# The first of eight experts taken out of the loop, and 24 transposes placed between its products

## The chip, the cores and the metric

The kernel runs on one core of one Trainium2 chip. Its time is the device time of that core in microseconds (us). The engines named here are PE (TensorE, matrix products), ACT (ScalarE), DVE (VectorE), POOL (GpSimd) and SP (SyncE, which starts most transfers). PEld is TensorE's weight load, which overlaps PE. PEldq is the sequencer that feeds both.

## The reference

Three parts follow one another. An attention over 8 heads of 768 tokens, in which a query sees only the keys of its hash bucket. A mixture of 8 experts, each token going to one of them. A dense layer with a Mish activation.

```python
x = attn_out.transpose(0, 2, 1, 3).reshape(768, 512)
expert_idx = np.argmax(x @ w_gate, axis=1)          # one expert for each token
for i in range(N):                                  # at most `capacity` tokens an expert
    if counts[e] < capacity:
        disp[e, counts[e]] = x[i]
h = np.maximum(np.einsum('ecd,edf->ecf', disp, w1), 0.0)    # 512 -> 1024
y = np.einsum('ecf,efd->ecd', h, w2)                        # 1024 -> 512
out[i] = gate_w[i] * y[expert_idx[i], pos[i]]
...
h = x @ w_in; sp = log1p(exp(h)); out = (h * tanh(sp)) @ w_out   # 512 -> 2048 -> 512
```

N is 768 tokens, D is 512, E is 8 experts, F is 1024, and the capacity is 192.

## The kernel before

**From tokens to slots.** The change lies in the expert part. Tokens are sorted by expert: each gets a slot, and one expert's tokens then lie side by side. The scaled rows `xg` (128 tokens x 512 features, six tiles) are scattered by slot into a buffer `rows` in device memory by POOL (L452), and one transfer on SP's queue reads all of them back into `xg` in slot order (L384, semaphore `back`). The experts need them with the features on the partitions, in `xs` (4 groups of 128 features, 768 slots). The first 192 slots don't take this way: PE multiplies `xg` by a one-hot matrix (L675), ACT and DVE copy the result from PSUM to `xs` (L922, L1196), and so the first expert can run before the read back has landed. For the experts behind it PE transposes the rows read back, 24 blocks of 128 x 128 (L736), ACT and DVE copy them to `xs` in six pieces (L956, L959, L1230, L1233).

**One expert.** `window(W)` of PE first computes the hidden layer: 8 chunks of 128, each a sum over 4 feature groups (L696), into PSUM banks 0 to 3, two chunks a bank. ACT and DVE apply the ReLU and copy to `hs` (L937, L1211). Then the second product (L712) in two halves of 256 output features: the first into banks 4 and 5, the second into banks 6 and 7. ACT copies each half to `yh`, DVE puts what that rounding lost into `yl` (L944, L1217). W is the number of token columns: the count of the expert, read from memory into a register by `load_bounds` (L285), picks one of three bodies, 128, 144 or 192 columns wide.

**What sets the order.** Every engine runs its own program in the order written, and waits on semaphores. PE, ACT and DVE each have a loop over the 8 experts. A block at the end of the loop body (`pe.If(e < 1)`, L729) is taken for the first expert alone: PE waits there for `back` and for the copies of the first expert's output (`ya`, `yd`), transposes into banks 4, 5, 0, 1, 2, 3, raising `xt` after each bank, and waits until all six copies are done (`xa`, `xd`, L739 and L740) before it goes to the second expert. DVE also takes the token numbers `toki` from the rows read back (L1235).

SP has its own loop. It starts the next expert's first weights (`wa`, L352) when half of the hidden layer, and then all of it, is done (`Hw`); the second weights (`wb`, L356) when the first half of the second product is done (`Yc`) and then the second (`Yw`). Behind these stand waits for `xt` 6 and `tokw`, and the loads of a piece of the dense layer's weights (L361, L362). POOL waits for `xt` 6 and `tokw` too before it prepares these weights (L460 to L466).

Of the kernel before, what the change touches and what calls it, by code (L numbers as in the profile page):

```python
# [27 lines left out]
ALU = mybir.AluOpType  # L28
ACT = mybir.ActivationFunctionType
AX = mybir.AxisListType  # L30

P = 128
# [38 lines left out]
def attention_moe_mish(nc, kt, qt, vt, first, proj1, projs, foldw, w1, w2, w_in, w_out, cf, cb, out,  # L71
                       f32_at, b16_at, capacity):
    NPAIR, _, T = kt.shape
# [24 lines left out]
    with ExitStack() as ctx:  # L98
# [16 lines left out]
        def c32(name):  # L115
            return cfs[:, f32_at[name][0]:f32_at[name][1]]
# [360 lines left out]
        def _(pe):  # L477
# [189 lines left out]
                last = mm(ps[:, 1, 0:E], c16("ones"), oh[:, t, :], start=(t == 0), stop=(t == NT - 1))  # L667
            last.then_inc(s["gpos"], 1)
            keep_clock(16)
            pe.addr_align(256, offset=0, max_nops=4)  # L670
            for t in range(NT):
                pe.wait_ge(s["hotr"], t + 1)
                pe.wait_ge(s["xgd"] if t % 2 else s["xga"], t // 2 + 1)
# [8 lines left out]
            pe.wait_ge(s["bnd"], 1)  # L682


            with pe.Fori(0, E) as e:
                st, n_e = load_bounds(pe, e)

                def window(W):
                    pe.wait_ge(s["zy"], 1)
                    pe.wait_ge(s["Ha"], 2 + 2 * e)  # L690
                    pe.wait_ge(s["Hd"], 2 + 2 * e)
                    for fc in range(KF):
                        if fc % (KF // 2) == 0:
                            pe.wait_ge(s[f"wa{2 * fc // KF}"], 16 * (e + 1))
                        for kd in range(KD):
                            last = mm(ps[:, fc // 2, (fc % 2) * WIDE:(fc % 2) * WIDE + W],  # L696
                                      wa[:, 2 * fc // KF, kd, P * (fc % (KF // 2)):P * (fc % (KF // 2)) + P],
                                      xs[:, kd, bass.ds(st, W)],
                                      start=(kd == 0), stop=(kd == KD - 1), skip_group_check=True)
                        if fc % 2:  # L700
                            last.then_inc(s["Hw"], 1)
                    for half in range(2):
                        pe.wait_ge(s["ya"], 2 * e + half + 1)
                        pe.wait_ge(s["yd"], 2 * e + half + 1)
                        pe.wait_ge(s[f"wb{half}"], 16 * (e + 1))
                        for fc in range(KF):
                            if half == 0 and fc % 4 == 0:
                                pe.wait_ge(s["Ha"], 2 + 2 * e + fc // 4 + 1)
                            elif half == 0 and fc % 4 == 2:
                                pe.wait_ge(s["Hd"], 2 + 2 * e + fc // 4 + 1)  # L710
                            for k in range(KD // 2):
                                last = mm(ps[:, 4 + half * KD // 2 + k, 0:W], wb[:, half, fc, P * k:P * k + P],  # L712
                                          hs[:, fc, 0:W], start=(fc == 0), stop=(fc == KF - 1))
                        last.then_inc(s[("Yc", "Yw")[half]], 1)

                pe.br_cond(n_e < NARROW + 1, "pe_narrow", "pe_more")
                with nc.body("pe_more", valid_engines=[pe.engine]):
                    pe.br_cond(n_e < MIDDLE + 1, "pe_middle", "pe_wide")
                with nc.body("pe_middle", valid_engines=[pe.engine]):
                    window(MIDDLE)  # L720
                    pe.br("pe_window_done")
                with nc.body("pe_narrow", valid_engines=[pe.engine]):
                    window(NARROW)
                    pe.br("pe_window_done")
                with nc.body("pe_wide", valid_engines=[pe.engine]):
                    window(WIDE)
                    pe.br("pe_window_done")
                nc.switch_bb("pe_window_done")
                with pe.If(e < 1):  # L729
                    pe.wait_ge(s["back"], 16)  # L730
                    pe.wait_ge(s["ya"], 3)
                    pe.wait_ge(s["yd"], 3)
                    for b in (4, 5, 0, 1, 2, 3):
                        for i in range(4):
                            kd, t = (2 * (b - 4) + i // 2, 4 + i % 2) if b > 3 else (b, i)
                            last = mm(ps[:, b, P * i:P * i + P], xg[:, t, P * kd:P * kd + P], c32("ident"),  # L736
                                      is_transpose=True, start=True, stop=True)
                        last.then_inc(s["xt"], 1)
                    pe.wait_ge(s["xa"], 3)  # L739
                    pe.wait_ge(s["xd"], 3)  # L740


            pe.wait_ge(s["ya"], 2 * E + 2)
# [61 lines left out]
        def _(act):  # L805
# [125 lines left out]
            with act.Fori(0, E) as e:  # L931
                st, n_e = load_bounds(act, e)

                def window(W):
                    for b in (0, 2):
                        act.wait_ge(s["Hw"], 4 * e + b + 1)
                        av(hs[:, 2 * b:2 * b + 2, 0:W],  # L937
                           ps[:, b, 0:2 * WIDE].rearrange("p (a c) -> p a c", a=2)[:, :, 0:W],
                           ACT.Relu).then_inc(s["Ha"], 1)
                    for half in range(2):  # L940
                        ks = slice(half * KD // 2, (half + 1) * KD // 2)
                        act.wait_ge(s[("Yc", "Yw")[half]], e + 1)
                        act.wait_ge(s["yd"], 2 * e + half + 1)
                        av(yh[:, ks, bass.ds(st, W)], ps[:, 4:8, 0:W][:, ks, :], ACT.Copy).then_inc(s["ya"], 1)  # L944
                with act.If(n_e > NARROW):
                    with act.If(n_e > MIDDLE):
                        window(WIDE)
                    with act.Else():
                        window(MIDDLE)
                with act.Else():  # L950
                    window(NARROW)
                with act.If(e < 1):
                    for n, b in enumerate((4, 0, 2)):
                        act.wait_ge(s["xt"], 2 * n + 1)
                        if b == 4:
                            av(xs[:, 0:2, P * 4:T], ps[:, 4, :].rearrange("p (k c) -> p k c", k=2),  # L956
                               ACT.Copy).then_inc(s["xa"], 1)
                        else:
                            av(xs[:, b, 0:P * 4], ps[:, b, :], ACT.Copy).then_inc(s["xa"], 1)  # L959


            def split_in(f):
# [61 lines left out]
        def _(dve):  # L1024
# [180 lines left out]
            with dve.Fori(0, E) as e:  # L1205
                st, n_e = load_bounds(dve, e)

                def window(W):
                    for b in (1, 3):
                        dve.wait_ge(s["Hw"], 4 * e + b + 1)  # L1210
                        V.tensor_scalar(hs[:, 2 * b:2 * b + 2, 0:W],  # L1211
                                        ps[:, b, 0:2 * WIDE].rearrange("p (a c) -> p a c", a=2)[:, :, 0:W],
                                        0.0, None, ALU.max).then_inc(s["Hd"], 1)
                    for half in range(2):
                        ks = slice(half * KD // 2, (half + 1) * KD // 2)
                        dve.wait_ge(s["ya"], 2 * e + half + 3)
                        V.tensor_tensor(yl[:, ks, bass.ds(st, W)], ps[:, 4:8, 0:W][:, ks, :],  # L1217
                                        yh[:, ks, bass.ds(st, W)], ALU.subtract).then_inc(s["yd"], 1)
                with dve.If(n_e > NARROW):
                    with dve.If(n_e > MIDDLE):  # L1220
                        window(WIDE)
                    with dve.Else():
                        window(MIDDLE)
                with dve.Else():
                    window(NARROW)
                with dve.If(e < 1):
                    for n, b in enumerate((5, 1, 3)):
                        dve.wait_ge(s["xt"], 2 * n + 2)
                        if b == 5:
                            V.tensor_copy(xs[:, 2:4, P * 4:T],  # L1230
                                          ps[:, 5, :].rearrange("p (k c) -> p k c", k=2)).then_inc(s["xd"], 1)
                        else:
                            V.tensor_copy(xs[:, b, 0:P * 4], ps[:, b, :]).then_inc(s["xd"], 1)  # L1233
                    dve.wait_ge(s["back"], 16)
                    V.tensor_copy(toki[:, :], xg[:, :, DM]).then_inc(s["tokw"], 1)  # L1235


            dve.wait_ge(s["yd"], 2 * E + 2)
# [104 lines left out]
```

## Time and profile before

| | us |
|---|---|
| median of 3 runs | 426.9 (426.35 to 428.11) |
| the profiled execution | 426.21 |
| its span, first to last instruction | 424.4 |
| the first expert, first product to the end of the second | 158.5 to 173.0 |
| the loop over all experts on PE | 158.5 to 283.9 |

The span is what the profile's rows cover; the execution's own time is 1.8 us longer. Times in rows count from the start of the span. A PE product of float32 operands shows up as two records for each instruction of the program, a transpose as one. "Idle before" in a row is the time in which its engine stood still, and behind the arrow stands what ended it; "issue" means nothing that the profile shows.

### The profile page before, as it was taken

To read this page: it belongs to the slowest core of one execution; us is meant where nothing else is said; L and a number is where in the kernel's file an instruction comes from. 1 tells how busy PE (TensorE), PEld (TensorE's weight loads), DVE (VectorE), ACT (ScalarE), POOL (GpSimd) and SP (SyncE) were. 2 spreads that over 40 slices of the span, in tenths; PEclk is the share of its full clock that TensorE was granted. 3 is DMA by queue.
4 is the path that set the end of the run, shared out by engine and by line. 5 is a ranking of instruction groups with operands and counts; after the bars stand their busy time and mean duration, and the time that the engine had idled before them with its cause. 6 is when DMAs were issued, how large, how long until landed. Compare 5 with 4: busy or idle time off the path is not lost.

```text
span 424.4 us, 7214 instructions
## 1 busy us (share of the span) xinstructions
PE 403.6 (95%) x2665; PEld 370.1 (87%) x2666; DVE 250.0 (59%) x431; ACT 200.3 (47%) x388; POOL 81.0 (19%) x77
## 2 busy tenths in 40 slices
PE   8888999999999899799999999989999999999995
PEld 3577898898998589799999999989899899989984
DVE  4878889989998530201111011117999998777761
ACT  6868969959787120201011101105767664554441
POOL 1810320320500050391633600000000000000005
PEclk9999999999999999999999999999999999999999
DMA  8855913964300246958899999900000000000003
GB/s 301 257 106 161 236 28 103 299 132 117 158 2 2 73 172 242 381 188 338 301 345 353 353 363 351 377 25 2 0 2 0 2 1 2 1 0 2 0 2 148
DMA packets 15451, 62.85 MB, mean 148 GB/s; under 512 B 2112, under 2 KB 2752, under 8 KB 11328
## 3 DMA queue, kind: packets, MB, share of 16 engines
q1 hardware_dynamic: 14032, 58.51, 40.9%
q0 software_dynamic: 960, 3.15, 1.9%
q10 hardware_dynamic: 432, 0.83, 0.6%
q8 instruction: 17, 0.28, 0.3%
q14 instruction: 10, 0.08, 0.1%
HBM read 49.89 MB, written 3.15 MB: 125 GB/s over the span
## 4 chain that ended last, share of the span: by engine, by line
PE 82%; DVE 9%; ACT 5%; issue 2%; DMA 1%; POOL 0%; ACTq 0%; DVEq 0%
PE ps L784 15%; PE ps L696 14%; PE ps L712 14%; PE ps L758 13%; PE ps L642 6%; PE ps L615 6%; PE ps L531 6%; DVE ptl L1126 2%; PE ps L599 2%; DVE nmax L1080 2%; PE ps L675 2%; PE ps L494 2%; PE ps L540 1%; ACT prob L869 1%; ACT pth L907 1%
## 5 line engine op out<-in xcount | busy, mean ns | idle before, releaser
L696 PE MATMUL ps<-xs,ring 128*128 x512 | 61.6, 282 | 4.2 <-issue 2.9
L696 PEld LDWEIGHTS ps<-xs,ring 128*128 128x128 f32 x512 | 60.1, 196 | 5.8 <-issue 5.7
L712 PE MATMUL ps<-hs,ring 128*128 128x128 f32 (+1 forms) x512 | 59.2, 276 | 0.0
L712 PEld LDWEIGHTS ps<-hs,ring 128*128 128x128 f32 x512 | 58.5, 192 | 0.0
L907 ACT ACTIVATE pth<-ps 128x384 fp32r<-128x384 f32 x96 | 42.1, 495 | 20.1 <-PE ps L642 19.6
L1126 DVE TENSOR_TENSOR ptl<-ps,pth 128x384 fp32r<-128x384 f32 x96 | 48.9, 550 | 3.7 <-ACT pth L907 3.5
L1080 DVE TENSOR_REDUCE nmax<-ps 128x1 f32<-128x768 f32 x48 | 45.7, 954 | 8.0 <-PE ps L531 5.9
L531 PE MATMUL ps<-ops 128*128 128x384 f32 x192 | 44.0, 351 | 1.4 <-ACT prob L869 1.4
L758 PE MATMUL ps<-yh,wih 128*128 128x384 f32 x128 | 43.0, 336 | 2.3 <-ACT yh L944 1.3
L869 ACT ACTIVATE prob<-ps,nmax 128x768 f32<-128x768 f32 x48 | 43.5, 906 | 2.0 <-DVE nmax L1080 1.8
L758 PE MATMUL ps<-yh,winlo 128*128 128x384 f32 x128 | 42.9, 335 | 0.0
L758 PE MATMUL ps<-yl,wih 128*128 128x384 f32 x128 | 42.8, 335 | 0.0
L642 PE MATMUL ps<-cfs,prob 128*128 128x128 f32 x288 | 41.3, 276 | 1.5 <-DVE ptl L1126 1.5
L1217 DVE TENSOR_TENSOR yl<-ps,yh 128x256 f32 (+1 forms) x16 | 6.9, 429 | 56.7 <-ACT yh L944 56.7
L642 PEld LDWEIGHTS ps<-cfs,prob 128*128 128x128 f32 x288 | 33.1, 140 | 7.2 <-DVE ptl L1126 4.5
L1211 DVE TENSOR_SCALAR hs<-ps 128x256 f32<-128x256 f32 (+1 forms) x16 | 6.9, 429 | 54.3 <-PE ps L696 54.3
L471 POOL DMA_INDIRECT out<-outs,toki x6 | 5.8, 969 | 171.2 <-DVE outs L1303 170.3
L944 ACT ACTIVATE yh<-ps 128x256 f32 (+1 forms) x16 | 6.2, 388 | 67.5 <-PE ps L712 67.5
L784 PE MATMUL ps<-woh,gl 128*128 128x512 f32 x96 | 37.6, 392 | 0.0
L784 PE MATMUL ps<-woutlo,gh 128*128 128x512 f32 x96 | 37.6, 391 | 0.0
L784 PE MATMUL ps<-woh,gh 128*128 128x512 f32 x96 | 37.3, 389 | 0.0
L615 PE MATMUL ps<-pth,vs 128*128 128x384 f32 x96 | 36.3, 378 | 0.6 <-DVE ptl L1126 0.6
(153 smaller groups left out, 684.0 us busy)
## 6 DMA issues: line engine op xcount, KB each, us to landing
ring<-in_w SPq DMA_DIRECT2D x32, 1024.0 KB, 7.3
winraw<-in_w_in SPq DMA_DIRECT2D x8, 512.0 KB, 5.9
woutraw<-in_w_out SPq DMA_DIRECT2D x8, 512.0 KB, 6.7
ops<-kh SPq DMA_DIRECT2D x12, 192.0 KB, 3.5
ops<-qh SPq DMA_DIRECT2D x6, 384.0 KB, 5.8
xg<-rows SPq DMA_DIRECT2D x1, 1539.0 KB, 8.8
raw<-in_vt SPq DMA_DIRECT2D x4, 384.0 KB, 5.2
raw<-in_qt SPq DMA_DIRECT2D x3, 384.0 KB, 6.7
```

What stands on the lines that cost most here:

```text
L494: last = mm(o, w[:, kq, :], pair[x][:, c, :], start=(n == 0), stop=(n == 5))
L531: last = mm(ps[:, 2 * b + c, 0:HALF], o[:, a, P * u:P * u + P], o[:, kk, c * HALF:c * HALF + HALF], start=(a == QA), stop=(a == QB), skip_ ...
L615: last = mm(ps[:, OB, 0:HALF], vs[:, (m // 4) % 2, ch, (m // 2) % 2, :, :].rearrange("p a d -> p (a d)"), x[:, m % 2, ch, :, :].rearrange( ...
L642: last = mm(ps[:, TB[b], P * ch:P * ch + P], prob[:, n % 2, HALF * b + P * ch:HALF * b + P * ch + P], c32("ident"), is_transpose=True, sta ...
L696: last = mm(ps[:, fc // 2, (fc % 2) * WIDE:(fc % 2) * WIDE + W], wa[:, 2 * fc // KF, kd, P * (fc % (KF // 2)):P * (fc % (KF // 2)) + P], x ...
L712: last = mm(ps[:, 4 + half * KD // 2 + k, 0:W], wb[:, half, fc, P * k:P * k + P], hs[:, fc, 0:W], start=(fc == 0), stop=(fc == KF - 1))
L758: last = mm(ps[:, bank + c, 0:HALF], w[:, kd, :], y[:, kd, c * HALF:c * HALF + HALF], start=(n == 0), stop=(n == 3 * KD - 1))
L784: last = mm(ps[:, t, :], g[:, f % 4, ts], w, start=(first and n == 0), stop=(final and n == 2), skip_group_check=True)
L869: av(prob[:, n % 2, :].rearrange("p (c n) -> p c n", c=2), SB[n % 2], ACT.Exp, bias=nmax[:, n % 4:n % 4 + 1], accum_out=rowsum[:, n:n + 1] ...
L907: av(pth[:, (n // HT) % 2, HT * b:HT * b + HT, n % HT, :], ps[:, TB[b], 0:HALF].rearrange("p (a c) -> p a c", c=P), ACT.Copy).then_inc(s[" ...
L1080: V.tensor_reduce(nmax[:, n % 4:n % 4 + 1], SB[n % 2], AX.XY, ALU.max, negate=True).then_inc(s["max"], 1)
L1126: V.tensor_tensor(ptl[:, m2, HT * b:HT * b + HT, u, :], ps[:, TB[b], 0:HALF].rearrange("p (a c) -> p a c", c=P), pth[:, m2, HT * b:HT * b ...
```

## The change

The first expert is written out ahead of the loop on PE, ACT and DVE, and the loop runs over the other seven. `window` now takes the expert: with a fixed number (`first`) it has the transposes within it. Eight of them (slots 512 to 767) stand between the hidden layer and the second product, into banks 6 and 7. Sixteen stand between the halves of the second product, into banks 0 to 3. The wait for `back` stands ahead of the first eight. The wait for all copies (`xa` 3, `xd` 3) goes to the start of every later expert; ahead of the second half there is a wait for one copy of each engine, since that half writes banks 6 and 7. ACT and DVE copy the pieces at the matching places. The alignment of PE's code ahead of L675 goes from offset 0 to offset 48. SP's and POOL's programs are as before.

```diff
-            pe.addr_align(256, offset=0, max_nops=4)
+            pe.addr_align(256, offset=48, max_nops=4)
...
-            with pe.Fori(0, E) as e:
-                st, n_e = load_bounds(pe, e)
...
-                with pe.If(e < 1):
-                    pe.wait_ge(s["back"], 16)
-                    pe.wait_ge(s["ya"], 3)
-                    pe.wait_ge(s["yd"], 3)
-                    for b in (4, 5, 0, 1, 2, 3):
-                        for i in range(4):
-                            kd, t = (2 * (b - 4) + i // 2, 4 + i % 2) if b > 3 else (b, i)
-                            last = mm(ps[:, b, P * i:P * i + P], xg[:, t, P * kd:P * kd + P], c32("ident"),
-                                      is_transpose=True, start=True, stop=True)
-                        last.then_inc(s["xt"], 1)
+            def turn(tiles, bank):
+
+                for i, (kd, t) in enumerate(tiles):
+                    last = mm(ps[:, bank, P * i:P * i + P], xg[:, t, P * kd:P * kd + P], c32("ident"),
+                              is_transpose=True, start=True, stop=True)
+                last.then_inc(s["xt"], 1)
+
+            def window(e, st, W):
+                first = isinstance(e, int)
+                pe.wait_ge(s["zy"], 1)
+                pe.wait_ge(s["Ha"], 2 + 2 * e)
+                pe.wait_ge(s["Hd"], 2 + 2 * e)
+                if not first:
                     pe.wait_ge(s["xa"], 3)
                     pe.wait_ge(s["xd"], 3)
+                for fc in range(KF):
...
+                if first:
+                    pe.wait_ge(s["back"], 16)
+                    for b in range(2):
+                        turn([(2 * b + i // 2, 4 + i % 2) for i in range(4)], 6 + b)
+                for half in range(2):
+                    pe.wait_ge(s["ya"], 2 * e + half + 1)
+                    pe.wait_ge(s["yd"], 2 * e + half + 1)
+                    pe.wait_ge(s[f"wb{half}"], 16 * (e + 1))
+                    if first and half == 1:
+                        for kd in range(KD):
+                            turn([(kd, t) for t in range(4)], kd)
+                        pe.wait_ge(s["xa"], 1)
+                        pe.wait_ge(s["xd"], 1)
+                    for fc in range(KF):
...
+            expert(0, "pe_first")
+            with pe.Fori(1, E) as e:
+                expert(e, "pe_next")
...
+                if isinstance(e, int):
+                    act.wait_ge(s["xt"], 1)
+                    av(xs[:, 0:2, P * 4:T], ps[:, 6, :].rearrange("p (k c) -> p k c", k=2),
+                       ACT.Copy).then_inc(s["xa"], 1)
...
+                    av(yh[:, ks, bass.ds(st, W)], ps[:, 4:8, 0:W][:, ks, :], ACT.Copy).then_inc(s["ya"], 1)
+                    if isinstance(e, int) and half == 0:
+                        for kd in (0, 2):
+                            act.wait_ge(s["xt"], 3 + kd)
+                            av(xs[:, kd, 0:P * 4], ps[:, kd, :], ACT.Copy).then_inc(s["xa"], 1)
```

DVE's part is like ACT's, with bank 7 and the groups 1 and 3, and `toki` behind the copy of bank 7.

PE's order in the first expert, in the body of 128 columns, from the end of the hidden layer on. Before:

```order
L696 MATMUL ps<-xs,ring_84 128x128 x15
L703 REGISTER_ALU
L708 REGISTER_ALU [waits s_wb0,s_yd,s_ya]
L712 MATMUL ps<-hs,ring_85 128x128 [waits s_Ha]
L712 MATMUL ps<-hs,ring_85 128x128 x3
L712 MATMUL ps<-hs,ring_85 128x128 [waits s_Hd]
```

And in the changed kernel, up to the second half:

```order
L704 MATMUL ps<-xs,ring_84 128x128 x15
L688 MATMUL ps<-cfs,xg 128x128 [waits s_back]
L688 MATMUL ps<-cfs,xg 128x128 x7
L729 MATMUL ps<-hs,ring_85 128x128 [waits s_wb0,s_Ha,s_yd,s_ya]
L729 MATMUL ps<-hs,ring_85 128x128 x3
L729 MATMUL ps<-hs,ring_85 128x128 [waits s_Hd]
L729 MATMUL ps<-hs,ring_85 128x128 x3
L729 MATMUL ps<-hs,ring_85 128x128 [waits s_Ha]
L729 MATMUL ps<-hs,ring_85 128x128 x3
L729 MATMUL ps<-hs,ring_85 128x128 [waits s_Hd]
L729 MATMUL ps<-hs,ring_85 128x128 x3
L688 MATMUL ps<-cfs,xg 128x128 [waits s_wb1,s_yd,s_ya]
```

L696 and L704 are the hidden layer, L712 and L729 the second product, L688 a transpose. The wait for `s_back` now stands right behind the hidden layer, with the whole second product of the first expert behind it.

PE's order at the end of the first expert. Before, behind the last of the three bodies:

```order
L727 UNCONDITIONAL_BRANCH
L729 COMPARE_AND_BRANCH
L736 MATMUL ps<-cfs,xg 128x128 [waits s_yd,s_ya,s_back]
L736 MATMUL ps<-cfs,xg 128x128 x23
L729 UNCONDITIONAL_BRANCH [waits s_xd,s_xa]
L685 REGISTER_ALU
L685 COMPARE_AND_BRANCH
```

And in the changed kernel, from there into the loop:

```order
L746 UNCONDITIONAL_BRANCH
L750 UNCONDITIONAL_BRANCH
L750 ISA
L285 TENSOR_LOAD bounds
L735 COMPARE_AND_BRANCH
L737 COMPARE_AND_BRANCH
L695 REGISTER_ALU [waits s_zy]
L702 ISA [waits s_xa,s_xd,s_Hd,s_Ha]
L704 ISA [waits s_wa0]
L704 MATMUL ps<-xs,ring_84 128x144
```

The test at L729 and the transposes are gone from the loop body; the wait for the copies stands behind the load of the bounds, and not ahead of it.

## Rows read from the trace of the kernel before

**Rows 1.** The page: busy time of each engine, and the chain by engine.
```profile
PE 403.6 (95%) x2665; PEld 370.1 (87%) x2666; DVE 250.0 (59%) x431; ACT 200.3 (47%) x388; POOL 81.0 (19%) x77
...
PE 82%; DVE 9%; ACT 5%; issue 2%; DMA 1%; POOL 0%; ACTq 0%; DVEq 0%
```

**Rows 2.** The chain of waits, 150 to 290 us: start us, us, what.
```profile
158.16 0.33 issue
158.49 7.41 PE ps L696 x64
165.90 7.15 PE ps L712 x64
173.04 2.63 PE ps L736 x24
175.68 0.02 issue
175.70 0.70 DVE xs L1233
176.40 2.15 issue
178.56 9.03 PE ps L696 x64
187.59 7.15 PE ps L712 x64
194.74 0.10 issue
194.84 8.11 PE ps L696 x64
...
225.23 0.14 issue
...
269.29 0.08 issue
269.37 7.41 PE ps L696 x64
```

**Rows 3.** The waits, 155 to 200 us: who waited, us in total, times, longest.
```profile
PE ps L696 <- issue: 2.9, 1, 2.9
```

**Rows 4.** Windows around the first expert's end, all engines, granted clock, DMA.
```profile
165.90:173.00 7.10, 7.10 (x66) 7.10 (x66) 0.85 (x2) 0.38 (x1) 0.00 (x0) 1.00 1.03 420
173.00:175.70 2.70, 2.66 (x25) 2.42 (x23) 1.71 (x4) 1.91 (x4) 0.00 (x0) 1.00 1.02 419
175.70:178.50 2.80, 0.00 (x0) 0.00 (x0) 0.77 (x2) 0.16 (x1) 1.72 (x2) 1.00 0.90 310
178.80:182.10 3.30, 3.30 (x17) 3.30 (x17) 0.00 (x0) 0.00 (x0) 2.94 (x4) 0.50 0.73 293
182.30:187.60 5.30, 5.30 (x50) 5.30 (x49) 0.42 (x1) 0.66 (x2) 4.76 (x7) 1.00 0.46 131
```

**Rows 5.** Timeline, 157 to 182 us: start us, us, instruction.
```profile
160.92 0.40 SPq L384 DMA_DIRECT2D xg<-rows  x1
```

**Rows 6.** DMA issues, 158 to 175 us: size, median us to landing.
```profile
ring<-in_w SPq DMA_DIRECT2D x4, 1024.0 KB, 7.9
xg<-rows SPq DMA_DIRECT2D x1, 1539.0 KB, 8.8
```

**Rows 7.** Groups of instructions, 158 to 290 us: count, busy us, mean ns.
```profile
L1217 DVE TENSOR_TENSOR yl<-ps,yh 128x256 f32 (+1 forms) x16 | 6.9, 429 | 56.7 <-ACT yh L944 56.7
...
L944 ACT ACTIVATE yh<-ps 128x256 f32 (+1 forms) x16 | 6.2, 388 | 67.5 <-PE ps L712 67.5
L1233 DVE COPY xs<-ps 128x512 f32<-128x512 f32 x2 | 1.4, 692 | 0.2 <-PE ps L736 0.2
L959 ACT ACTIVATE xs<-ps 128x512 f32<-128x512 f32 x2 | 1.2, 598 | 0.5 <-PE ps L736 0.5
```

**Rows 8.** Waits of POOL, 140 to 424 us.
```profile
POOL wih L460 <- DMA woutraw<-in_w_out: 27.4, 3, 9.6
```

**Rows 9.** The loop's test at L729 on PE's sequencer: min/median/max ns.
```profile
L729 PEldq COMPARE_BRANCH  x9: 77/208/213, 171.2 to 282.0; - x9
```

More of the change, by code:

```diff
@@ new lines, in window @@
+                if first:
[7 more added lines that the diff above has]
+                    if first and half == 1:
+                        for kd in range(KD):
+                            turn([(kd, t) for t in range(4)], kd)
+                        pe.wait_ge(s["xa"], 1)
+                        pe.wait_ge(s["xd"], 1)
+                    for fc in range(KF):
+                        if half == 0 and fc % 4 == 0:
+                            pe.wait_ge(s["Ha"], 2 + 2 * e + fc // 4 + 1)
+                        elif half == 0 and fc % 4 == 2:
+                            pe.wait_ge(s["Hd"], 2 + 2 * e + fc // 4 + 1)
+                        for k in range(KD // 2):
+                            last = mm(ps[:, 4 + half * KD // 2 + k, 0:W], wb[:, half, fc, P * k:P * k + P],
+                                      hs[:, fc, 0:W], start=(fc == 0), stop=(fc == KF - 1))
+                    last.then_inc(s[("Yc", "Yw")[half]], 1)
@@ new lines, in expert @@
+            def expert(e, name):
+                st, n_e = load_bounds(pe, e)
+                pe.br_cond(n_e < NARROW + 1, name + "_narrow", name + "_more")
+                with nc.body(name + "_more", valid_engines=[pe.engine]):
+                    pe.br_cond(n_e < MIDDLE + 1, name + "_middle", name + "_wide")
+                with nc.body(name + "_middle", valid_engines=[pe.engine]):
+                    window(e, st, MIDDLE)
+                    pe.br(name + "_done")
+                with nc.body(name + "_narrow", valid_engines=[pe.engine]):
+                    window(e, st, NARROW)
+                    pe.br(name + "_done")
+                with nc.body(name + "_wide", valid_engines=[pe.engine]):
+                    window(e, st, WIDE)
+                    pe.br(name + "_done")
+                nc.switch_bb(name + "_done")
@@ L930, in _, with window @@
             act.wait_ge(s["Hd"], 2)
-            with act.Fori(0, E) as e:
-                st, n_e = load_bounds(act, e)
[L934 to L944, printed above, removed]
+            def window(e, st, W):
+                for b in (0, 2):
+                    act.wait_ge(s["Hw"], 4 * e + b + 1)
+                    av(hs[:, 2 * b:2 * b + 2, 0:W],
+                       ps[:, b, 0:2 * WIDE].rearrange("p (a c) -> p a c", a=2)[:, :, 0:W],
+                       ACT.Relu).then_inc(s["Ha"], 1)
+                if isinstance(e, int):
+                    act.wait_ge(s["xt"], 1)
+                    av(xs[:, 0:2, P * 4:T], ps[:, 6, :].rearrange("p (k c) -> p k c", k=2),
+                       ACT.Copy).then_inc(s["xa"], 1)
+                for half in range(2):
+                    ks = slice(half * KD // 2, (half + 1) * KD // 2)
+                    act.wait_ge(s[("Yc", "Yw")[half]], e + 1)
+                    act.wait_ge(s["yd"], 2 * e + half + 1)
+                    av(yh[:, ks, bass.ds(st, W)], ps[:, 4:8, 0:W][:, ks, :], ACT.Copy).then_inc(s["ya"], 1)
[3 more added lines that the diff above has]
+                            av(xs[:, kd, 0:P * 4], ps[:, kd, :], ACT.Copy).then_inc(s["xa"], 1)
@@ L945, in _, with expert @@
+            def expert(e):
+                st, n_e = load_bounds(act, e)
                 with act.If(n_e > NARROW):
                     with act.If(n_e > MIDDLE):
-                        window(WIDE)
+                        window(e, st, WIDE)
                     with act.Else():
-                        window(MIDDLE)
+                        window(e, st, MIDDLE)
                 with act.Else():
[L951 to L959, printed above, removed]
+                    window(e, st, NARROW)
@@ L962, in split_in @@
+            expert(0)
+            with act.Fori(1, E) as e:
+                expert(e)
             def split_in(f):
@@ L1204, in _, with window @@
             dve.wait_ge(s["Hd"], 2)
-            with dve.Fori(0, E) as e:
-                st, n_e = load_bounds(dve, e)
[L1208 to L1218, printed above, removed]
+            def window(e, st, W):
+                for b in (1, 3):
+                    dve.wait_ge(s["Hw"], 4 * e + b + 1)
+                    V.tensor_scalar(hs[:, 2 * b:2 * b + 2, 0:W],
+                                    ps[:, b, 0:2 * WIDE].rearrange("p (a c) -> p a c", a=2)[:, :, 0:W],
+                                    0.0, None, ALU.max).then_inc(s["Hd"], 1)
+                if isinstance(e, int):
+                    dve.wait_ge(s["xt"], 2)
+                    V.tensor_copy(xs[:, 2:4, P * 4:T],
+                                  ps[:, 7, :].rearrange("p (k c) -> p k c", k=2)).then_inc(s["xd"], 1)
+                    dve.wait_ge(s["back"], 16)
+                    V.tensor_copy(toki[:, :], xg[:, :, DM]).then_inc(s["tokw"], 1)
+                for half in range(2):
+                    ks = slice(half * KD // 2, (half + 1) * KD // 2)
+                    dve.wait_ge(s["ya"], 2 * e + half + 3)
+                    V.tensor_tensor(yl[:, ks, bass.ds(st, W)], ps[:, 4:8, 0:W][:, ks, :],
+                                    yh[:, ks, bass.ds(st, W)], ALU.subtract).then_inc(s["yd"], 1)
+                    if isinstance(e, int) and half == 0:
+                        for kd in (1, 3):
+                            dve.wait_ge(s["xt"], 3 + kd)
+                            V.tensor_copy(xs[:, kd, 0:P * 4], ps[:, kd, :]).then_inc(s["xd"], 1)
@@ L1219, in _, with expert @@
+            def expert(e):
+                st, n_e = load_bounds(dve, e)
                 with dve.If(n_e > NARROW):
                     with dve.If(n_e > MIDDLE):
-                        window(WIDE)
+                        window(e, st, WIDE)
                     with dve.Else():
-                        window(MIDDLE)
+                        window(e, st, MIDDLE)
                 with dve.Else():
[L1225 to L1235, printed above, removed]
+                    window(e, st, NARROW)
@@ L1238, in _ @@
+            expert(0)
+            with dve.Fori(1, E) as e:
+                expert(e)
             dve.wait_ge(s["yd"], 2 * E + 2)
```

48 lines of the change are left out of this document (8 added, 40 removed).

## The prediction

> **What bounds the kernel now.** I read the page first, for the engine that bounds. PE is busy 95% of the span and holds 82% of the chain that ended last [rows 1], so whatever stops PE, or is put into its program, moves the end by its own length. Then the chain in order of time, in the stretch of the experts [rows 2]. There the reader is to see one row after another of PE's products: 7.41 us of hidden layer and 7.15 us of second product for an expert of 128 columns, and between experts 0.08 to 0.14 us marked "issue". The exception is the turn from the first expert to the second. It has the 24 transposes (2.63 us), a link (0.02), a copy by DVE (0.70) and 2.15 us of "issue", and behind it a hidden layer that takes 9.03 us where that of the first expert and of the last took 7.41. The view of waits gives the same hole as one idle time of PE of 2.9 us [rows 3]. The windows say what the long hidden layer is: while PE stands still and the moment after, the clock is granted in full, then it is 0.50 of full speed (1.2 GHz) for the window from 178.8 to 182.1, and 1.00 again from 182.3 [rows 4]. So the turn costs 2.87 us of standing still and 9.03 - 7.41 = 1.62 us of slow products: 4.49 us together, 1.05% of the run. That is all that this change can win there.
>
> Last I looked for what the moved instructions wait for, and this decides. The transposes read what the read back brings. SP starts it at 160.92 [rows 5], and it lands 8.8 us later [rows 6], at 169.72. The transposes of before began at 173.04 [rows 2], 3.3 us after the landing, so that the wait for it cost nothing and is in no row of waits. The changed kernel asks for it behind the first hidden layer, which ends at 165.90 [rows 2]. Between SP's issue and the landing nothing changes: SP's program is the same, and all that lets it go on (the scatter, `Hw` 2 and `Hw` 4 of the first hidden layer) comes before PE's new wait.
>
> **The change part by part**, as the path from 165.90 to the end of the second expert's hidden layer, 187.59 before, which is 21.69 us.
>
> 1. *The new wait for the read back.* From 165.90 to 169.72 are 3.82 us. To this comes the time from a released wait to the first product; the nearest row is the 0.33 of "issue" ahead of the first hidden layer [rows 2], which has some register work in it that a transpose doesn't have. Bounds 0 and 0.33, I take 0.18: a standstill of 4.0 us. Behind the waiting transpose stand on PE the whole second product, and behind that ACT's and DVE's copies of `yh` and `yl`, SP's `Yc` and `Yw`, and POOL's `xt`.
>
> 2. *Transposes and the second product.* They are the same instructions: 2.63 + 7.15 = 9.78 us. A switch from products to transposes is in the rows already, 165.90 + 7.15 to 173.04, with no gap. I take 0 for the further switches.
>
> 3. *The wait for the copies.* ACT and DVE copy the four big pieces while PE has the second half of 3.58 us (half of 7.15) before it. DVE is the later one: counted from the end of the first half, a `yh` of 0.39, a `yl` of 0.43, and two copies of 0.69 [rows 7], the last of them not before the sixteenth transpose at 16 x 2.63/24 = 1.75 us, thus done by about 1.75 + 0.1 + 0.69 = 2.5 us; PE asks for it at 1.75 + 3.58 = 5.3. Cover of 2.8 us; without it, it would cost what is missing. The wait for one copy ahead of the second half is for a piece whose transposes were done a half (3.58 us) earlier. Cost 0, and the 0.72 us of before are gone.
>
> 4. *The turn into the loop.* Before, PE's sequencer could load the bounds, branch and pick the body only after the last copy, and this is the 2.15. Now it can do so while the queued products run, as at every later turn, where 0.08 to 0.14 stay in view [rows 2]. I take 0.10; the upper bound is the 2.15 of a turn with no cover. In the six later turns of the loop the test at L729 (0.208 us [rows 9]) falls away, two waits come in, and the code sits elsewhere: between all of the 0.1 at each turn gone (-0.6) and as much again (+0.6). I take 0.
>
> 5. *The second expert's hidden layer at full clock*: 7.41.
>
> 6. *The clock.* The trace has one standstill of this size, 2.87 us, and it cost 1.62 us of slow products [rows 2, 4]. This one is 4.0 us, so I expect it to be answered too. The slow stretch may begin inside the longer standstill and lose less. Bounds 0 and, for two such stretches, 3.24; I take 1.2, near the one row and somewhat under it.
>
> 7. *What waits further down.* The two second-weight loads start later, by about the new standstill and the transposes ahead of them: 173.04 - 165.90 was the whole second product, now `Yc` comes near 165.9 + 4.0 + 0.88 + 3.58 + 1.2 = 175.6 and `Yw` near 181. With 7.9 us to land [rows 6] they are there by 183.5 and 189; PE asks for them at about 188.4 and 192. Cover of 3 to 5 us, cost 0. DMA traffic left undone at 170 is caught up in the windows with shares of 0.73 and 0.46 [rows 4]. POOL starts its weights about 1 us later and later waits 27.4 us for its own transfers [rows 8]: 0.
>
> The sum: 4.0 + 9.78 + 0.10 + 7.41 + 1.2 = 22.49, against 21.69: **0.8 us longer**. Without the terms of clock it would be 21.29 against 20.07 at full clock: the new standstill of 4.0 and the turn's 0.10 outweigh the 2.87 that go. On the profiled execution this gives 427.0; that one lies 0.7 below the median of the runs shown, so the median should go from 426.9 to **427.7**.
>
> On the clock, the rows first. From 173.0 to 175.7 PE did nearly nothing but transposes, and the granted clock was 1.00 there and stayed at 1.00 until 178.5 at least [rows 4]: transposes at full clock did not by themselves bring it down at once. The Trainium skill ("TensorE: Matmul & The Clock Gate", Part 4: PE-mode transpose) says the contrary, that transposes don't count as PE being busy in the way products do. By that rule the eight transposes behind the standstill would belong to it, and the clock would come back only later; by the row they count. What that case would give in time is the first rival.
>
> **The rivals.**
>
> *A. The slow clock lasts twice as long (slower).* The place is the stretch behind the standstill: eight transposes first, then products. At half speed the eight take 1.75 instead of 0.88 us, so 4.0 us of standstill and 1.75 of transposes come before the first product. If the clock stays at 1.2 GHz over two stretches like that of [rows 4], the loss is 2 x 1.62 = 3.24 and the sum 24.53: +2.8 us, 429.7. It decides from a loss of 2.5 us on. For it: the standstill is 1.1 us longer than the one that cost 1.62. Against it: the clock through the transposes of before. By the skill's rule above this is the expected case; no row here shows such a long stretch.
>
> *B. The gap closes as meant (faster).* If the rows were there when PE asks, 4.0 and the clock's 1.2 fall away: 17.29 against 21.69, -4.4 us, 422.5. It needs a landing 3.8 us earlier, at 5.0 us from issue instead of 8.8. For it speaks nothing in the rows, since the transfer and its neighbours (the next expert's first weights, started meanwhile) are unchanged.
>
> *C. The clock doesn't fall, or falls and recovers while PE stands.* The loss is 0 and the sum 21.29: -0.4 us, 426.5, still no change that can be told.
>
> *D. The turn into the loop is not covered.* PE's first expert has three bodies of its own, so it jumps over one to reach the loop, and over another to the body of 128 columns in it, into code not run before. Uncovered, this is up to the 2.15 us of the open turn: 22.49 + 2.05 = 24.54, +2.9, 429.8. Against it: the third expert was the first to use another body (8.11 us, wider), and its turn showed 0.10 us [rows 2]. The Trainium skill ("Runtime: NRT & Kernel Launch", Instruction fetch mechanics) has it that a taken branch to code outside of what is held stalls until a transfer has brought it; by the rule this case is likelier than the row makes it.
>
> *E. The change does not do what it says.* PE's order shows the moved wait and the moved transposes, so this gets no chance.
>
> **How the numbers follow.** A measurement of this kernel can tell about 0.5%, 2.1 us, from no change: faster is under 424.8, slower over 429.0. The forecast with its neighbours, C among them, gets 0.78 (forecast 0.60, C 0.18); A 0.11; D 0.05, of which some ends inside the 2.1 us; B 0.03; anything unseen is spread over both sides with 0.03. So faster 0.05, no change 0.80, slower 0.15. The range takes in C with the later turns at their best, 426.0, and reaches to A at 429.7: 426.0 to 429.7.
>
> **What would show it.** In the profile after: an idle time of PE of about 4 us between the first hidden layer and the first transpose, released by the read back's landing near 169.7 (step 1); no gap from there to the second expert beyond 0.3 us (steps 3, 4); the second expert's hidden layer at 7.41 us, or longer by what is left of a slow stretch, and the granted clock near 0.5 somewhere between 168 and 174 (step 6); the last three experts' turns at 0.0 to 0.2 us. The prediction is wrong if that idle time is under 2 us, if the clock is low for over 5 us, or if a copy, a weight load or "issue" ends an idle time of PE over 1 us at the start of the second expert.

## The result, and the profile after

The changed kernel takes **435.38 us** (median of 4 runs, 435.29 to 437.29) against 426.91 us before (median of 4, 426.35 to 428.11). The ratio is **1.0205, 95% interval 1.017 to 1.0241**. It is slower by 8.5 us. The forecast was 427.7 us with a range up to 429.7. The profiled execution took 435.47 us, its span 433.7 us.

The chain of waits of the changed kernel in the stretch of [rows 2] (start us, us, what):

```profile
161.71 7.27 DMA xg<-rows
168.98 0.04 issue
169.02 1.97 PE ps L688 x8
170.99 4.15 PE ps L729 x32
175.14 1.75 PE ps L688 x16
176.89 3.57 PE ps L729 x32
180.46 7.83 issue
188.30 9.43 PE ps L704 x64
197.73 7.15 PE ps L729 x64
```

A transfer now stands on the chain, the read back, as the forecast had it. But the large new piece is the 7.83 us of "issue" at the turn from the first expert into the loop, where [rows 2] had 2.15. The view of waits shows both holes as idle time of PE, where [rows 3] had one of 2.9:

```profile
PE ps L704 <- issue: 7.8, 1, 7.8
PE ps L688 <- DMA xg<-rows: 3.0, 1, 3.0
```

The windows of the changed kernel (us; PE, PEld, DVE, ACT and POOL busy; granted clock; DMA share; GB/s) answer to [rows 4]:

```profile
166.00:169.00 3.00, 0.01 (x1) 0.00 (x0) 0.42 (x1) 0.00 (x0) 0.00 (x0) 0.94 1.04 392
169.00:171.00 2.00, 1.98 (x10) 1.98 (x10) 0.00 (x0) 0.60 (x1) 0.00 (x0) 0.50 1.00 422
171.00:175.10 4.10, 4.10 (x34) 4.10 (x34) 0.77 (x2) 0.00 (x0) 0.00 (x0) 0.87 0.54 230
...
180.40:188.30 7.90, 0.07 (x2) 0.01 (x1) 0.42 (x1) 0.38 (x1) 4.25 (x5) 0.84 0.71 268
188.30:192.50 4.20, 4.20 (x19) 4.20 (x20) 0.00 (x0) 0.38 (x1) 2.82 (x4) 0.50 0.03 7
192.60:197.70 5.10, 5.10 (x48) 5.10 (x48) 0.42 (x1) 0.38 (x1) 4.43 (x5) 1.00 0.47 132
```

Each hole of PE is followed by work at half clock (1.2 GHz): the eight transposes and the start of the second product at 169, the second expert's hidden layer at 188.3. In both the granted clock had fallen before the hole ended, as the 0.94 and 0.84 of the windows of the holes say. In the hole of 7.9 us no other engine ends the wait: ACT and DVE are done with their copies, and POOL does its own work.

What PE did in it is in the rows of its sequencer. The jump from the end of the 128-column body (L743) and the one that picks the body (L735) are, with min/median/max in ns:

```profile
L743 PEldq COMPARE_BRANCH  x7: 169/169/3809, 178.3 to 291.0; - x7
L735 PEldq COMPARE_BRANCH  x8: 69/201/4668, 156.0 to 277.9; - x8
```

and the same two jumps in the kernel before:

```profile
L724 PEldq COMPARE_BRANCH  x7: 169/169/293, 170.9 to 281.8; - x7
...
L716 PEldq COMPARE_BRANCH  x8: 69/201/334, 155.8 to 268.7; - x8
```

The medians are the same. Each of the two jumps took about 4 us once, the first at 178.3, the second at 183.0. Together they are 8.5 us. The products already queued cover 2.2 of it, so that 6.3 us of the hole of 7.8 are the jumps; the other 1.5 are the sequencer's own instructions between and behind them (0.56 of it the load of the bounds, L285). Beside each jump there is one packet on PE's queue for instructions (q8), here from 178 to 183 us (queue and kind: packets, MB, share):

```profile
q1 hardware_dynamic: 123, 0.88, 50.6%
q8 instruction: 1, 0.02, 1.2%
```

The two jumps ended 1.5 and 1.4 us after their packets did. Before, this queue moved one packet at 167.7 us and one at 174.6, while PE ran products and transposes, and then none until 286.7, over all later turns of the loop.

### The profile page after: what moved, and what is told of

It is laid out like the page before. It is cut to its first block, busy times and chain, and to the rows that moved or that the text cites. A ratio compares the mean times of both kernels' runs of the same rounds, so it can differ in the third digit from the quotient of the medians.

```text
span 433.7 us, 7175 instructions
## 1 busy us (share of the span) xinstructions
PE 405.4 (93%) x2664; PEld 372.0 (86%) x2666; DVE 249.8 (58%) x431; ACT 200.5 (46%) x388; POOL 81.2 (19%) x77
## 4 chain that ended last, share of the span: by engine, by line
PE 54%; DMA 3%; issue 3%; DVE 2%; ACT 2%; POOL 1%; ACTq 0%; DVEq 0%
PE ps L795 14%; PE ps L729 13%; PE ps L769 13%; PE ps L704 12%; DMA xg<-rows 2%; DMA rows<-xg,sloti 1%; PE ps L688 1%; DVE nt__125 L1267 1%; POOL rows L452 0%; ACT lt L1006 0%; DVE nt__125 L1284 0%; ACT at__124 L1009 0%; DVE hn L1282 0%; DVE hn L1289 0%; DVE at__124 L1264 0%
## 5 line engine op out<-in xcount | busy, mean ns | idle before, releaser
L704 PE MATMUL ps<-xs,ring 128*128 x512 | 61.9, 283 | 8.6 <-issue 7.8
L704 PEld LDWEIGHTS ps<-xs,ring 128*128 128x128 f32 x512 | 60.5, 197 | 9.8 <-issue 9.6
L729 PE MATMUL ps<-hs,ring 128*128 128x128 f32 (+1 forms) x512 | 60.0, 278 | 0.0
L729 PEld LDWEIGHTS ps<-hs,ring 128*128 128x128 f32 x512 | 59.3, 194 | 0.0
```

## The experiments

My theory after the result (**code**): PE waits for its own instructions. Where it jumps over a body that it does not run, the target is not loaded yet, and the jump lasts until a transfer has brought it. Rivals: the transposes' new place and their waits (**spread**), the alignment, and the weights' traffic.

### The first expert peeled, the transposes left at the end

```diff
             expert(0, "pe_first")
+            pe.wait_ge(s["back"], 16)
+            pe.wait_ge(s["ya"], 3)
+            pe.wait_ge(s["yd"], 3)
+            for b in (4, 5, 0, 1, 2, 3): ...      # as before the change
+            pe.wait_ge(s["xa"], 3)
+            pe.wait_ge(s["xd"], 3)
             with pe.Fori(1, E) as e:
```

> The first expert ahead of the loop, the transposes behind its last product and the wait for all copies as before the change. Theory (code): PE's two branches of 3.8 and 4.7 us in the changed kernel are waits for code that is not loaded when PE jumps over a body it does not run. Then at least the jump over the loop's first body (144 columns) shows such a branch, with nothing to hide it behind the wait for the copies: 4 to 9 us more than before, 431 to 436 us, and no idle time for the read back. Rival (spread): the long branches come from the spread transposes and their waits; then this is like before, 426 to 428 us.

434.62 us, ratio 1.0187 (1.0149 to 1.0225) with 426.37 before. With no transpose moved, nearly the whole loss is there. The chain:

```profile
177.00 6.17 issue
183.17 9.09 PE ps L701 x64
...
199.41 3.36 issue
202.77 9.78 PE ps L701 x64
```

6.17 us at the first turn where [rows 2] had 2.15, and 3.36 us at the second, where the loop's exit from the 128-column body is taken for the first time (that jump, L731, lasts 3.686 us at 197.3). At the first turn the jump itself takes only 0.41 us, and some 4.4 of the 6.17 us go by between two instructions of the sequencer inside the new body (L701, 178.7 to 183.2), with no jump between them. The packet of code there ended at 181.8. So code can be late in a straight run too. That the spread transposes alone make the long branches is out.

### The transposes spread, with the first expert still in the loop

```diff
+                    with pe.If(e < 1):
+                        pe.wait_ge(s["back"], 16)
+                        for b in range(2): turn(...)         # eight, ahead of the second product
                     for half in range(2):
...
+                        if half == 1:
+                            with pe.If(e < 1): ...           # sixteen, and the waits for one copy each
```

> The transposes between the products as in the changed kernel, but the first expert still in the loop (tests for the first expert within the bodies). Theory (code): no long branch; what is left is the idle time for the read back, about 3.0 us, and one slow stretch of the clock, 1.2 to 1.7 us: the prediction's own sum, 427 to 428.5 us. Rival (spread): a gap of several us at the turn to the second expert, 433 us or more.

434.22 us, ratio 1.0199 (1.0169 to 1.023). My number (427 to 428.5 us) failed: I had expected no long branch without the peeling. But each of the three bodies is now longer by the transposes, and the jump over the 192-column body took 3.781 us:

```profile
169.56 1.09 PE ps L688 x8
170.65 3.57 PE ps L729 x32
174.22 1.75 PE ps L688 x16
175.97 3.57 PE ps L729 x32
179.54 4.07 issue
183.61 9.68 PE ps L703 x64
```

So it is not the peeling as such. Both ways of writing it lengthen the code that is jumped over.

### The same, with the wait for the read back and all transposes between the halves

The block of eight moves behind the first half, ahead of the sixteen.

> As spread in the loop, but the wait for the read back and all 24 transposes stand between the halves of the second product. The first half ends near 169.6 us, the read back landed at 169.0 to 169.7: idle time under 0.4 us, no slow clock, turn of about 0.1 us. Both theories on the read back: 4.0 to 4.5 us less than before, 422.3 to 423 us. If the copies were late instead, an idle time ended by ACT or DVE at the second expert's start.

429.95 us, ratio 1.0075 (1.0045 to 1.0105). The 422.3 to 423 us that I had expected needed a turn without a long jump; the jump of 4.177 us stays, while the idle time for the read back falls from 3.0 to 0.3 us:

```profile
PE ps L703 <- issue: 5.1, 2, 4.4
PE ps L688 <- DMA xg<-rows: 0.3, 1, 0.3
```

The medians of this kernel and of spread_loop differ by 4.3 us, the profiled executions (430.27 and 431.85) by 1.6 only. The profiled one of spread_loop was the fastest of its four, and the clock stayed full behind its wait for the read back; what made the other three 2 to 3 us longer is in no trace.

### The changed kernel with its bodies in another order

```diff
-    more, middle, narrow, wide                 # both sets
+    first expert: more, wide, middle, narrow;  loop: narrow, more, middle, wide
```

> The changed kernel with the order of PE's bodies changed: for the first expert the body that runs (128 columns) last, for the loop first, so that from the one to the other no body is jumped over; the jump over two bodies is now ahead of the first expert. Theory (code): the turn falls from 7.8 us to under 0.5; a long branch shows ahead of the first hidden layer and delays it by 1.5 to 3 us, which the wait for the read back then gives back in part: 426 to 428.5 us. Rival (not the code's place, but the peeled loop's start as such): the turn stays near 7.8 us, 435 us or more.

431.99 us, ratio 1.0148 (1.0113 to 1.0182). The turn into the loop went from 7.83 us to nothing:

```profile
175.84 3.57 PE ps L729 x32
179.41 7.15 PE ps L704 x64
186.56 7.15 PE ps L729 x64
193.71 5.33 issue
199.04 10.19 PE ps L704 x64
```

No instruction was removed; only the order of the bodies differs. The long branches went to the places where two bodies are jumped over now: 4.130 us ahead of the first hidden layer, as expected, and 5.302 us at the end of the second expert, which I had not expected and which took back most of what the turn had given. With it the expected 426 to 428.5 us was missed by 3.5.

### One body that never runs, put into the kernel before

```diff
-                    pe.br_cond(n_e < MIDDLE + 1, "pe_middle", "pe_wide")
+                    pe.br_cond(n_e < MIDDLE + 1, "pe_middle", "pe_most")
...
+                with nc.body("pe_most", valid_engines=[pe.engine]):
+                    pe.br_cond(n_e < 250, "pe_wide", "pe_never")
...
+                with nc.body("pe_never", valid_engines=[pe.engine]):
+                    for i in range(64):                      # 16 in the smaller one
+                        mm(ps[:, 4, 0:P], wb[:, 0, i % KF, 0:P], hs[:, i % KF, 0:P], start=True, stop=True)
+                    pe.br("pe_window_done")
                 nc.switch_bb("pe_window_done")
```

The count of an expert is at most 192, so the test in `pe_most` never picks the new body, and an expert of 128 or 144 columns does not reach the test.

> The kernel before, with one more body in PE's program that never runs, 64 products (256 instructions, 16 KB), between the body of 192 columns and the transposes. Nothing else changes. Theory (code): the first jump from the 128-column body over both takes 3.8 to 5 us instead of 0.29; PE's queue hides 2.2 of it, the transposes start 1.8 to 2.8 us later: 428.3 to 429.5 us, and no long branch on later turns. Rival (the long branches come with the peeled loop or the spread transposes, or with the traffic of the weights): like before, 426 to 427.5 us.

433.64 us, ratio 1.0145 (1.011 to 1.018) with 427.73 before: **6 us for code that is never executed**. The jump over it took 5.865 us, and the later ones the usual 0.169:

```profile
L724 PEldq COMPARE_BRANCH  x7: 169/169/5865, 171.6 to 289.4; - x7
```

It cost more than expected (428.3 to 429.5 us), for two reasons. The jump was longer than my 5 us, so that PE stood 4.0 us; and the clock fell in that hole, at 177.0 us, so that the 24 transposes took 5.37 us where [rows 2] have 2.63.

> As dead_16k with 16 products in the body that never runs (64 instructions, 4 KB): the stretch jumped over is as long as in spread_loop, where the jump took 3.8 us. Theory (code, by distance): again 3.5 to 5 us. If the branch is short (under 0.5 us), it is not the distance alone that decides but also where the code lies.

One run, 429.7 us. The jump took 0.302 us, so the distance alone does not decide. But the run behind it was interrupted in the middle of the transposes:

```profile
173.64 2.29 PE ps L742 x21
175.94 1.66 issue
177.60 0.56 PE ps L742 x3
```

The trace has a packet of code that ended at 176.35, 1.25 us before the transposes went on. At peel_only's first turn and in split_bodies below a stop in straight code ended 1.4 us after such a packet. My reading is that the jump landed in code that was there, and that the piece behind it was not.

### The turn without the weights' traffic

```diff
                 hold(sp, s["passed_sp"], s["Yc"], i + 1)
+                sp.wait_ge(s["Hw"], 4 * i + 6)
                 second_weights(i + 1, 0)
```

> The changed kernel with SP's load of the next expert's second weights held until that expert's hidden layer is half done, so that no weights move during the turn into the loop. The time as a whole is longer, since the weights come late. Theory (code): the two long branches stay within 3.3 and 5 us. Rival (traffic): they are long because the code's transfer queues behind the weights; without these they fall under 2 us each.

One run, 446.27 us, which says nothing of the question, since the weights come late in every turn. The two branches do:

```profile
L744 PEldq COMPARE_BRANCH  x7: 169/169/2248, 179.4 to 301.8; - x7
...
L736 PEldq COMPARE_BRANCH  x8: 69/201/2288, 156.7 to 286.9; - x8
```

2.25 and 2.29 us, with a DMA share of 0.02 from 179.4 to 185.4, against 3.81 and 4.67 in the changed kernel with a share of 0.71 (its window from 180.4 to 188.3 above). Neither expectation held: the branches are shorter than the 3.3 us of the theory and longer than the 2 us of the rival. About 2.25 us is what such a jump took without traffic, and what is above it, 1.6 and 2.4 us here, comes with the traffic of the weights.

The traces of all runs show where the two parts lie. There are 13 jumps of more than 1.5 us in eight kernels, and each has one packet of 16,384 bytes on q8. **Every one of these jumps ended 1.3 to 1.5 us after the end of its packet**, with traffic or without. What differs is when the packet began: 0.5 and 0.2 us ahead of the jump in this kernel, and 1.3 to 3.5 us into the jump in the ten of 3.69 us and more, the latest in dead_16k, with a DMA share of 1.01 during the jump.

### The alignment alone

`offset=48` back to `offset=0`.

> The changed kernel with the alignment of PE's code ahead of L675 back at offset 0 (48 in the changed kernel). Theory (code not loaded when jumped to): code moves by less than five instructions, so both branches of about 4 us stay: 434 to 436.5 us. Rival (alignment): the branches are long because of where within 256 the code begins; then they fall under 1 us and the time to 427 to 428.

438.81 us, ratio 1.027 (1.0228 to 1.0313), above the 434 to 436.5 us expected. The two branches stay (3.827 and 4.615 us), and the second turn got 1.64 us of its own from another branch of 1.867. The alignment is not the cause. This kernel is slower than the changed one, and a shift of less than five instructions in where pieces of code end is the likely reason, which is argued and not shown.

### Shorter bodies, the transposes once in the program

Three kernels keep the first expert in the loop and cut the bodies, so that the widths share the transposes:

```diff
-                window: hidden layer + half 0 + half 1, in three widths
+                by_width("pe_upper", hidden layer [+ half 0])
+                by_width("pe_low0", lambda W: second(0, W))    # not in split_bodies
+                with pe.If(e < 1): ...                         # back, 24 transposes, xa 1, xd 1
+                by_width("pe_low1", lambda W: second(1, W))
```

> As spread_loop_late (first expert in the loop, wait for the read back and all 24 transposes between the halves of the second product), but PE's three bodies end ahead of the transposes, the transposes stand in the program once, and the second half has three short bodies of its own. No jump is then longer than about 200 instructions. Theory (code): no branch over 1 us; with the read back landing at 169.0 to 170.5 against a first half that ends near 169.6 to 170 an idle time under 0.9 us; clock full; 422 to 424 us. Rival (what costs is the transposes' new place, not the jumps): as spread_loop_late, 429 to 430 us.

425.35 us, ratio 0.9953 (0.9934 to 0.9973), between the 422 to 424 us of the theory and the rival's 429. No long branch, but a stop of 1.06 us ahead of the last transpose, 0.8 us of waiting for DVE's copy of what that transpose wrote (L1242), and the clock fell (5.46 us for a half of 3.57).

> As split_early with all 24 transposes and the wait for the read back between the halves. In split_bodies PE still stood 1.7 us in straight code behind a jump, and a slow stretch followed (5.46 us for a half of 3.57). With shorter bodies PE reaches each new piece of code earlier. If these stops go: 421.5 to 423.5 us. If they stay, as split_bodies, 424.5 to 426 us.

**423.73 us, ratio 0.992 (0.9896 to 0.9945)**: the version that beats both kernels, by 3.4 us against the 427.18 of before measured beside it, 0.2 us above the expected 421.5 to 423.5. Its chain:

```profile
170.61 2.84 PE ps L688 x24
...
173.51 3.83 PE ps L720 x32
177.34 0.41 issue
177.75 7.42 PE ps L703 x64
```

PE waits 0.6 us for the read back and 0.4 at the turn; the second hidden layer takes 7.42 us, where it took 9.03 in [rows 2], and the granted clock is 0.999 over the whole run, with no stretch at 1.2 GHz between 150 and 300 us. It wins most of the 4.49 us that the prediction had counted as the most there was.

> The transposes where the changed kernel has them, eight behind the hidden layer with the wait for the read back, sixteen between the halves; but the first expert in the loop, and PE's bodies cut into three short sets with the transposes once between them, so that no jump is longer than about 140 instructions. Theory (code): this is the changed kernel without its code cost, and the prediction's sum for the rest should hold: idle for the read back 3.0 to 4.0 us, one slow stretch of the clock, no branch over 1 us, turn under 0.3 us: 426.5 to 429 us. Rival (the place of the transposes costs more than that sum): 431 us or more.

430.07 us, ratio 1.0057 (1.0034 to 1.0081), 1.1 us above the expected 426.5 to 429 and under the rival's 431. This is the changed kernel's placement without its long jumps:

```profile
171.74 1.97 PE ps L688 x8
173.71 5.33 PE ps L720 x32
179.03 1.75 PE ps L688 x16
180.78 3.57 PE ps L720 x32
184.35 0.30 issue
184.66 7.41 PE ps L703 x64
```

Asking for the read back ahead of the second product costs 6.3 us against asking half an expert later (430.07 - 423.73): 3.9 us of idle time in this execution, whose read back landed later, against 0.6 in split_three, and 2.85 us of slow clock (1.97 for 0.88, 5.33 for 3.57).

## Why the prediction was wrong

The forecast of no change and the time were wrong; the failing step is number 4, the turn into the loop, which I took to be hidden behind queued products. By the prediction's own steps, from the end of the first hidden layer to the end of the second expert's, 31.72 us (166.01 to 197.73) where I had 22.49:

1. *The wait for the read back.* Right in kind. 3.01 us measured, 4.0 forecast: the transfer landed 7.27 us after its issue instead of 8.8. That is 1.0 us too much.
2. *Transposes and products*, at full clock 9.78 us: as counted. The 1.66 us above it are clock, under 5 and 6.
3. *The copies*: hidden, as counted. No idle time of PE is ended by ACT or DVE at the second expert's start.
4. **The turn**: 0.10 forecast, **7.83 measured**, of which 6.3 are the two jumps to code that was not loaded and 1.5 the sequencer's own instructions. This is 7.73 of the 9.2 us that the sum lacked. I had the mechanism as rival D, with two mistakes. I bounded it by the 2.15 us of the open turn, but that row is the sequencer's own work and holds no load of code: it begins at 176.40, and the last packet of code had ended at 175.6. The trace of before has no jump over 0.334 us in the loop's branches, so that its rows gave no upper bound. And I took the third expert's first use of the 144-column body (0.10 us) for evidence that first visits are free. But that body lies between the test and the 128-column body, and no packet of code moved at its turn, so that this was a jump into code that was held already. The loop of the changed kernel lay beyond a longer body than any that was jumped over before. The Trainium skill's rule ("Runtime: NRT & Kernel Launch", Instruction fetch mechanics), that a taken branch to code outside of the window held stalls until a transfer brings it, speaks against this change, and near_bodies, dead_16k and quiet agree with it. I had given rival D 0.05 on the strength of that one row.
5. and 6. *The clock*: 1.2 us forecast, 3.7 measured. 1.66 of it follow the wait for the read back (1.97 - 0.88 and 4.15 - 3.58, near the 1.62 of [rows 2]). The other 2.0 (9.43 against the 7.41 of [rows 2]) come with the hole at the turn, and so belong to step 4. In split_early, without that hole, the first part was 2.85 us, which is above the 2.5 from which rival A decides: rival A was nearer than 0.11 had it.
7. *What waits further down*: cost nothing, and the later turns gained 0.9 us (197.73 to 293.21 is 95.48, before 187.59 to 283.94 is 96.35), as the gaps of about 0.1 us between experts went. I had 0 with 0.6 as the bound.

-1.0 + 7.73 + 2.5 = 9.2 us over the sum, and 0.8 + 9.2 - 0.9 + 0.1 for a later start = 9.2 us, the difference of the two profiled executions (435.47 - 426.21 = 9.26). Rival B did not come: the read back was not there when PE asked.

Of the change, then, spreading at this place costs 2.4 to 2.9 us by itself (split_early, ratio 1.0057, medians 430.07 and 427.18), and spreading half an expert later gains 3.4 (split_three, 0.8%). The rest of the 8.5 us goes with the longer code that is jumped over, whether the bodies are written twice by the peeling or made longer by the transposes. What stays open is which instruction of the changed kernel falls at the end of a loaded piece: dead_4k, align0 and split_bodies suggest that it matters, and none measures it.

## What to carry to other kernels

A body that PE jumps over costs nothing to run, and here the jump over it took 4 to 6 us, once, where it was first taken; duplicating a loop's branches to peel an iteration adds such jumps at the very place that the peeling is to speed up. In a profile this is "issue" ahead of the first product behind a branch: look at the branch's longest duration against its median, and at the instruction queue. When a wait is moved earlier with the work that it guards, look up when its transfer lands before anything else, and place the work just behind that.

## What the runs showed of the hardware

- A jump beside which a packet of code moved held PE's sequencer 2.25 and 2.29 us with quiet queues (DMA share 0.00 and 0.01 during the jump), and 3.69 to 5.87 us with a share of 0.47 to 1.01 (ten jumps in seven kernels). One of 1.87 us in align0 is shorter than all of these; its packet had begun 0.4 us ahead of it. The packet has 16,384 bytes, and each jump ended 1.3 to 1.5 us after it.
- The loop's code stayed once it had been visited: in before no packet of PE's instructions from 175.6 to 286.7 us, and the later jumps take 0.169 us in the median.
- Straight code stopped too: 1.66 us within 24 transposes in dead_4k, 1.06 in split_bodies, 4.4 at peel_only's first turn, each until 1.25 to 1.4 us after the end of a packet of code.
- A hole of PE of about 3 us may or may not bring 1.2 GHz. The 3.0 us ahead of the read back was followed by it in the changed kernel (eight transposes in 1.97 us) and not in spread_loop (1.09 us), with the same instructions. In the holes of 4 to 8 us the clock fell before PE went on, and came back at 192.6 us in the changed kernel (products from 188.3), at 188.4 in spread_loop (from 183.6) and at 187.4 in spread_loop_late (from 181.3). The holes of under 0.7 us in split_three brought none. In the changed kernel eight transposes were the first work after the hole, and 1.00 was back by 172.1 us. In split_early, with the same order of work, it came back only at 177.3, so the runs don't settle what rival A asked.
